# Query-state products of four heads at a time in a fused attention and two-layer kernel

## What was changed

Heads 4 to 7 write the other half of the partitions than before. The query-state products and the score-value products are made in the order 0, 1, 4, 5, 2, 3, 6, 7. The output now takes the first 256 columns of two neighbouring banks, and the state update lies behind it in the second of them (for the fourth chunk, in a bank of its scores). The copy of the output on ScalarE waits for the state as well, except for the fourth and the last chunk. The rows of the first dense layer's weights that belong to heads 4 to 7 are swapped to match, by loading each slice with four transfers in place of one.

```diff
+H2 = H // 2
+WLOAD = 64
+ORDER = (0, 1, 4, 5, 2, 3, 6, 7)
...
         def out_bank(n):
-            return n % 2 if n < LEAD else 6
+            return 6 - 6 * (n % 2) if n < LEAD else 6
...
-        def state_bank(n):
-            return 6 if n < LEAD else 7
+        def out_of(b):
+            return psum[:, b:b + 2, 0:2 * P]
+        def state_of(n):
+            if isinstance(n, int) and n == LEAD - 1:
+                return psum[:, score_bank(n), 0:PAIRS * D]
+            at = out_bank(n) + 1 if isinstance(n, int) else 7
+            return psum[:, at, 2 * P:2 * P + PAIRS * D]
...
-                sp.dma_start(wd_raw[:, bass.ds(f, 1), :].rearrange("p a b -> p (a b)"), w_dense[f]).then_inc(s_wd[r], 16)
+                for to, of, cols in ((0, 0, slice(0, 2 * P)), (0, D, slice(2 * P, DM)), (D, 0, slice(2 * P, DM)), (0, 0, slice(DM, 2 * DM))):
+                    rows = P if to == of else D
+                    sp.dma_start(wd_raw[to:to + rows, bass.ds(f, 1), cols].rearrange("p a b -> p (a b)"),
+                                 w_dense[f, of:of + rows, cols]).then_inc(s_wd[r], 16)
...
-            def attn(n, b):
+            def attn(n, b, shared=False):
                 act.wait_ge(s_o, n + 3)
-                nc.scalar.activation(x_rows(n, 0), bank(b), ACT.Copy).then_inc(s_xh, 1)
+                if shared:
+                    act.wait_ge(s_st, n + 2)
+                nc.scalar.activation(by_halves(x_rows(n, 0)), out_of(b), ACT.Copy).then_inc(s_xh, 1)
...
                 def o(h):
-                    return psum[(h % 2) * D:(h % 2 + 1) * D, b, (h // 2) * P:(h // 2 + 1) * P]
+                    side, pair = (h + h // H2) % 2, h // 2
+                    return psum[side * D:(side + 1) * D, b + pair // 2, (pair % 2) * P:(pair % 2 + 1) * P]
...
-                for h in range(0 if first else H):
+                for h in () if first else ORDER:
                     rows = slice((h % 2) * D, (h % 2 + 1) * D)
-                    nc.tensor.matmul(o(h), state[rows, h // 2, :], q_dec[rows, u, h // 2, :], start=(h < 2), stop=False,
+                    nc.tensor.matmul(o(h), state[rows, h // 2, :], q_dec[rows, u, h // 2, :], start=(h % H2 < 2), stop=False,
                                      skip_group_check=True)
...
-                for h in range(H):
-                    mm = nc.tensor.matmul(o(h), kv_of(slot)[:, 1, h * D:(h + 1) * D], probs[:, u, h, :], start=(first and h < 2),
+                for h in ORDER:
+                    mm = nc.tensor.matmul(o(h), kv_of(slot)[:, 1, h * D:(h + 1) * D], probs[:, u, h, :], start=(first and h % H2 < 2),
                                           stop=True, skip_group_check=True)
...
             pe.wait_ge(s_st, LEAD + 1)
+            pe.wait_ge(s_xl, LEAD + 1)
             scores(LEAD, 0, 16 * (LEAD // 2), 6)
```

More of the change, by code:

```diff
@@ L261, in out_bank, with by_halves @@
         def out_bank(n):
-            return n % 2 if n < LEAD else 6
+            return 6 - 6 * (n % 2) if n < LEAD else 6
         def score_bank(n):
             return (4 - 2 * (n % 2)) if n < LEAD else 6
-        def state_bank(n):
-            return 6 if n < LEAD else 7
+        def out_of(b):
[5 more added lines that the diff above has]
+            return psum[:, at, 2 * P:2 * P + PAIRS * D]
+        def by_halves(x):
+            return x.rearrange("p (a n) -> p a n", a=2)
         T_PS, MISC = 6, 7
@@ L449, in _ @@
                 for f in (2 * u + 2, 2 * u + 3):
-                    dense_slice(f, f % WSEM, 16 * (f // WSEM) if f >= WSEM else None)
+                    dense_slice(f, f % WSEM, WLOAD * (f // WSEM) if f >= WSEM else None)
             with sp.Fori(3, 5) as m:
                 next_chunk(m * 2, 0, m * 2 - 2)
-                dense_slice(m * 4 - 6, 2, 16 * (m - 2))
-                dense_slice(m * 4 - 5, 3, 16 * (m - 2))
+                dense_slice(m * 4 - 6, 2, WLOAD * (m - 2))
+                dense_slice(m * 4 - 5, 3, WLOAD * (m - 2))
                 next_chunk(m * 2 + 1, 1, m * 2 - 1)
-                dense_slice(m * 4 - 4, 0, 16 * (m - 1))
-                dense_slice(m * 4 - 3, 1, 16 * (m - 1))
+                dense_slice(m * 4 - 4, 0, WLOAD * (m - 1))
+                dense_slice(m * 4 - 3, 1, WLOAD * (m - 1))
             next_chunk(CHUNKS - 2, 0, CHUNKS - 4)
             for f in range(FC1 - 2, FC1):
-                dense_slice(f, f % WSEM, 16 * (f // WSEM))
+                dense_slice(f, f % WSEM, WLOAD * (f // WSEM))
             next_chunk(CHUNKS - 1, 1, CHUNKS - 3)
@@ L755, in _ @@
             for n in range(LEAD - 1):
-                attn(n, out_bank(n))
-            act.wait_ge(s_wd[0], 16)
+                attn(n, out_bank(n), shared=True)
+            act.wait_ge(s_wd[0], WLOAD)
             split_in(0, 0, 0, False)
             split_out(0, 0, 0, False)
-            act.wait_ge(s_wd[1], 16)
+            act.wait_ge(s_wd[1], WLOAD)
             split_in(1, 1, 1, False)
@@ L805, in chunk_pair @@
                     if not last or r < 2:
-                        act.wait_ge(s_wd[(r + 2) % WSEM], 16 * (m + (r + 2) // WSEM - 1))
+                        act.wait_ge(s_wd[(r + 2) % WSEM], WLOAD * (m + (r + 2) // WSEM - 1))
                     split_in(n + 2, (m * 4 + (r - 6)) % FC1, r % 2)
@@ L809, in chunk_pair @@
                     if r % 2:
-                        attn(m * 2 + r // 2, 6)
+                        attn(m * 2 + r // 2, 6, shared=not (last and r == 3))
             chunk_pair(2, first=True)
@@ L973, in finish @@
                 elif first:
-                    nc.vector.tensor_copy(state[:].rearrange("p a b -> p (a b)"), bank(sb_)[:, 0:PAIRS * D]).then_inc(s_st, 1)
+                    nc.vector.tensor_copy(state[:].rearrange("p a b -> p (a b)"), sb_).then_inc(s_st, 1)
                 elif not last:
-                    nc.vector.tensor_tensor(state[:].rearrange("p a b -> p (a b)"), bank(sb_)[:, 0:PAIRS * D],
+                    nc.vector.tensor_tensor(state[:].rearrange("p a b -> p (a b)"), sb_,
                                             state_dec[:].rearrange("p a b -> p (a b)"), ALU.add).then_inc(s_st, 1)
                 dve.wait_ge(s_xh, n + 1)
-                nc.vector.tensor_tensor(x_rows(n, 1), bank(b), x_rows(n, 0).bitcast(F32),
+                nc.vector.tensor_tensor(by_halves(x_rows(n, 1)), out_of(b), by_halves(x_rows(n, 0)).bitcast(F32),
                                         ALU.subtract).then_inc(s_xl, 1)
@@ L995, in _ @@
                     scale(n + 1, (n + 1) % 2, score_bank(n + 1))
-                finish(n, out_bank(n), state_bank(n), first=(n == 0))
+                finish(n, out_bank(n), state_of(n), first=(n == 0))
             def leaky(n, r):
@@ L1160, in chunk_pair @@
                     leaky(n + 1, 1)
-                    finish(c, 6, 7, reset=reset and u == 1, last=last and u == 1)
+                    finish(c, 6, state_of(c), reset=reset and u == 1, last=last and u == 1)
             chunk_pair(2, reset=True)
@@ L1329, in scores, with attend @@
                         mm.then_inc(s_sc, 1)
-            def attend(n, u, slot, loaded, b, sb_, first=False, last=False):
+            def attend(n, u, slot, loaded, b, first=False, last=False, shared=True):
                 def o(h):
-                    return psum[(h % 2) * D:(h % 2 + 1) * D, b, (h // 2) * P:(h // 2 + 1) * P]
+                    side, pair = (h + h // H2) % 2, h // 2
+                    return psum[side * D:(side + 1) * D, b + pair // 2, (pair % 2) * P:(pair % 2 + 1) * P]
                 pe.wait_ge(s_xl, n + 1)
@@ L1337, in attend @@
                 pe.wait_ge(s_st, n + 1)
-                if b >= 6:
+                if shared:
                     pe.wait_ge(s_pr, 2 * n + 2)
                 pe.sem_inc(s_pass, 1)
-                for h in range(0 if first else H):
+                for h in () if first else ORDER:
                     rows = slice((h % 2) * D, (h % 2 + 1) * D)
-                    nc.tensor.matmul(o(h), state[rows, h // 2, :], q_dec[rows, u, h // 2, :], start=(h < 2), stop=False,
+                    nc.tensor.matmul(o(h), state[rows, h // 2, :], q_dec[rows, u, h // 2, :], start=(h % H2 < 2), stop=False,
                                      skip_group_check=True)
@@ L1354, in attend @@
                 for h in range(H):
-                    mm = nc.tensor.matmul(psum[(h % 2) * D:(h % 2 + 1) * D, sb_, (h // 2) * D:(h // 2 + 1) * D],
+                    mm = nc.tensor.matmul(state_of(n)[(h % 2) * D:(h % 2 + 1) * D, (h // 2) * D:(h // 2 + 1) * D],
                                           k_dec[:, u, h, :], kv_of(slot)[:, 1, h * D:(h + 1) * D], start=(h < 2), stop=True,
@@ L1374, in _ @@
                     warm(WARM[1])
-                attend(n, n % 2, n, 16, out_bank(n), state_bank(n), first=(n == 0))
+                attend(n, n % 2, n, 16, out_bank(n), first=(n == 0), shared=False)
             pe.wait_ge(s_chain, 5)
@@ L1495, in chunk_pair @@
                     layer2(n, 0, first=(first and u == 0))
```

(2 more changed lines are left out.)

## The computation

```python
# q, k, v: (2, 8, 768, 64); lam: (8,)
for b in range(nb):                                   # blocks along the sequence
    intra = einsum('bhic,bhjc->bhij', qb, kb) * Dmask
    intra = einsum('bhij,bhjd->bhid', intra, vb)
    inter = einsum('bhid,bhde->bhie', qb * lam_pow, kv_state)
    out[:, :, sl] = intra + inter
    kv_state = lam_block * kv_state + einsum('bhsd,bhse->bhde', kb * rev_pow, vb)
x = out.transpose(0, 2, 1, 3).reshape(1536, 512)      # tokens x (head, dim)
x = leaky_relu(x @ w_in, 0.01) @ w_out                # 512 -> 2048 -> 512
# then: each token goes to one of 8 experts, 512 -> 1024 -> 512, times its gate
```

## The kernel as it stood

| what | value |
|---|---|
| time, median of three runs | 503.13 us |
| profiled execution: time / span | 503.72 / 502.0 us |
| TensorE busy, share of the span | 484.4 us, 96% |
| ScalarE, VectorE, GpSimd busy | 36%, 39%, 41% |
| TensorE's share of the chain that ended last | 91% |

### Its profile

The page is one execution under the profiler, slowest core; times in us unless marked ns, Lnnn a source line. Parts: engine busy times, 40 slices in busy tenths (PEclk is TensorE's granted clock), DMA queues, the critical chain, the costliest instruction groups (busy, mean ns, idle before and its releaser), DMA issues.

```text
span 502.0 us, 8649 instructions
## 1 busy us (share of the span) xinstructions
PE 484.4 (96%) x2878; PEld 390.1 (78%) x2879; DVE 195.0 (39%) x416; ACT 181.1 (36%) x309; POOL 205.5 (41%) x222
## 2 busy tenths in 40 slices
PE   7799999999999999999999999999998999999993
PEld 6678888878887888887788888878886888888850
DVE  3533333343344722222572266667422293222210
ACT  1143433433344434444534455632222282222210
POOL 3776555446424356454444664413211152211000
PEclk9999999999999999999999999999999999999998
DMA  5974333442003080000650000041277738211100
GB/s 183 394 283 166 130 119 118 142 167 53 1 2 84 11 325 0 0 0 0 189 230 0 2 0 0 21 109 41 72 254 278 251 105 268 88 42 42 42 1 22
DMA packets 27898, 53.16 MB, mean 106 GB/s; under 512 B 8167, under 2 KB 15983, under 8 KB 27872
## 3 DMA queue, kind: packets, MB, share of 16 engines
q1 hardware_dynamic: 22448, 46.03, 27.0%
q0 software_dynamic: 2544, 6.77, 3.9%
q10 hardware_dynamic: 2880, 0.02, 0.3%
HBM read 46.40 MB, written 6.61 MB: 106 GB/s over the span
## 4 chain that ended last, share of the span: by engine, by line
PE 91%; DMA 4%; DVE 1%; issue 1%; ACT 1%; POOL 0%; SPq 0%; POOLq 0%; ACTq 0%; DVEq 0%
PE psum L1385 9%; PE psum L1393 9%; PE psum L1387 9%; PE psum L1395 9%; PE psum L1386 9%; PE psum L1394 8%; PE psum L1456 4%; PE psum L1476 4%; PE psum L1458 4%; PE psum L1478 4%; PE psum L1457 4%; PE psum L1477 4%; PE psum L1348 2%; PE psum L1343 2%; PE psum L1326 2%; PE psum L1466 2%
## 5 line engine op out<-in xcount | busy, mean ns | idle before, releaser
L592 POOL TENSOR_TENSOR wi_lo<-wd_raw,wi_hi 128x512 fp32r<-128x512 f32 x48 | 62.1, 1294 | 138.2 <-ACT wi_hi L748 138.1
L1385 PE MATMUL psum<-xT,wi_lo 128*128 128x512 f32 x192 | 76.6, 399 | 0.0
L1393 PE MATMUL psum<-act_lo,wo_hi 128*128 128x512 f32 x192 | 75.6, 394 | 0.4 <-DVE act_lo L1003 0.4
L1387 PE MATMUL psum<-xT,wi_hi 128*128 128x512 f32 x192 | 74.9, 390 | 0.0
L1386 PE MATMUL psum<-xT,wi_hi 128*128 128x512 f32 x192 | 74.8, 390 | 0.0
L1395 PE MATMUL psum<-act_hi,wo_hi 128*128 128x512 f32 x192 | 74.8, 389 | 0.0
L1394 PE MATMUL psum<-act_hi,wo_lo 128*128 128x512 f32 x192 | 74.7, 389 | 0.0
L1000 DVE SCALAR_TENSOR_TENSOR act_f<-psum,act_f 128x512 f32<-128x512 f32 x48 | 33.1, 690 | 96.3 <-ACT act_f L766 96.0
L766 ACT ACTIVATE act_f<-psum 128x512 f32<-128x512 f32 x48 | 28.6, 597 | 97.4 <-PE psum L1387 94.3
L597 POOL TENSOR_TENSOR wo_lo<-wd_raw,wo_hi 128x512 fp32r<-128x512 f32 x48 | 61.9, 1290 | 2.0 <-ACT wo_hi L753 2.0
L1003 DVE TENSOR_TENSOR act_lo<-act_f,act_hi 128x512 fp32r<-128x512 f32 x48 | 33.7, 702 | 33.6 <-ACT act_hi L768 33.6
(11 more groups left out here) (207 smaller groups left out, 705.6 us busy)
## 6 DMA issues: line engine op xcount, KB each, us to landing
we_raw<-w_exp SPq DMA_DIRECT2D x40, 512.0 KB, 4.6
wd_raw<-w_dense SPq DMA_DIRECT2D x16, 512.0 KB, 6.1
qk_in<-attn_qk SPq DMA_DIRECT2D x10, 512.0 KB, 3.4
kv_in<-attn_kv SPq DMA_DIRECT2D x10, 512.0 KB, 3.4
x_d<-x_r SPq DMA_DIRECT2D x12, 256.0 KB, 4.1
qk_more<-attn_qk SPq DMA_DIRECT2D x2, 512.0 KB, 7.3
kv_more<-attn_kv SPq DMA_DIRECT2D x2, 512.0 KB, 8.5
decay_mask<-pow_d SPq DMA_DIRECT2D x2, 256.0 KB, 3.9
```

The source lines that it names most:

```text
L592: nc.gpsimd.tensor_tensor(wi_lo[:, r, :], dense_raw(f, 0), wi_hi[:, r, :].bitcast(F32), ALU.subtract).then_inc(s_wil, 1)
L1385: nc.tensor.matmul(h, w_lo, hi, start=(c == 0), stop=False)
L1387: mm = nc.tensor.matmul(h, w_hi, hi, start=False, stop=(c == DC - 1))
L1393: nc.tensor.matmul(bank(ACC + c), hi, act_lo[:, r, :], start=first, stop=False)
```

## Measured

The edit saved 0.75% of the run time.

The changed kernel takes 500.9 us (median of 20 runs) beside 503.68 us for the kernel before (20 runs on the same chips). The ratio is 0.9925, with a 95% interval of 0.9904 to 0.9947: 3.8 us less, between 2.7 and 4.8. The two medians alone differ by 2.8 us, inside that interval; what follows goes by the ratio. The profiled execution has a span of 499.2 us, against 502.0 before.

What follows compares the result with a forecast made beforehand. TensorE was taken to bound the attention. Gains of 4.0 us in eight dense-pair chunks and 1.0 us in three ahead, less 1.0 us for score-value products, gave 503.1 - 4.0 = 499.1 us, range 496.8 to 502.3.

Steps and rivals of the forecast that it cites:

- the 1% that was thought likeliest: Whole kernel: a time within 1% of before, chance 0.61; faster by over 1% had 0.33, slower by over 1% 0.06.
- TensorE bounds the chunks: Attention chunks inside the dense pair: TensorE runs without a gap, so 0.5 us less in each of eight gives 4.0 us.
- four quarters overlap: Query-state products: four array quarters run at once, inferred from the router's tail, 54 ns per instruction in four column groups.
- The size of that term: State products in the dense pair: from 1.03 to about 0.52 us per chunk, 8 x 0.5 = 4.0 us less.
- the chunks done ahead: Three chunks ahead of the gapless stretch: 1.0 of 1.5 us gained, as TensorE and ScalarE's copy wait for VectorE's state.
- The half microsecond that was taken off the 1.5 us: Three chunks ahead of the gapless stretch: deducted for TensorE's 0.44 us wait for VectorE's state and ScalarE's copy waiting too.
- The step that failed: Score-value products: neighbouring heads on one half stop alternating, losing a tenth of 1.0 us, about 1 us over twelve chunks.
- the four transfers per slice cost nothing: Loads of the dense weights: four transfers per slice run ahead of need, so nothing was counted for them.

## Review

### Why the prediction was right, and where its terms were not

The main cause: four heads' query-state products run at once where two did. The trace shows four matmuls starting together every 109 ns instead of two, and the group went from 1.02 to 0.60 us in each of eleven chunks. With the places alone put back the group took 1.02 us again and the kernel, in the larger of two measurements, 504.03 us beside 504.06 us before; with the layout, order and wait alone it took 503.5 us. The kernel as changed took 500.9 us, against a forecast of 499.1 with a range of 496.8 to 502.3, and 0.75% less than before, inside the 1% that was thought likeliest. Part of that closeness is luck: the terms of the sum were off in both directions.

- That TensorE bounds the chunks, so that time off its group comes off the kernel, held. The chunks in the dense pair moved from 14.94 to 14.53 us apart, 8 x 0.42 = 3.4 us. With the state products made twice they were 14.95 us apart, and the kernel took 4.2 us more than the changed one.
- That four quarters overlap was inferred from four column groups in the last part of the kernel, 54 ns per instruction of 256 columns. It held: 109 ns from wave to wave with four as with two.
- The size of that term was too large. The prediction halved the whole group, 1.03 to 0.52 us, and counted 4.0 us for eight chunks; measured was 0.42 us each, 3.4 us in all. What halves is only the stream: 8 waves of 109 ns became 4. The other 0.15 us of 1.02 stay: the gap from the first to the second wave is 160 ns, not 109, and about 0.1 us passes behind the last wave before the next kind of product starts. A second set of state products behind the first cost 0.44 us where the first cost 0.60, which shows the same split. The Trainium skill, TensorEngine Tiling (Array Packing), Key Properties, says that a change of tiling mode drains TensorE, while tiles of one mode work independently. The trace agrees: the fixed 0.16 us is paid once per group and not by the second set, which has the same mode.
- For the chunks done ahead, 1.0 of 1.5 us was expected, since TensorE also waits there for VectorE's state and ScalarE's copy now comes later. The first dense product came 1.33 us earlier (29.22 to 27.89 us), but only 0.85 us of it are two faster groups. The other 0.48 us came from a load of queries and keys that landed at about 20.0 us instead of 20.5. The half microsecond that was taken off the 1.5 us went at another place than named: the first group's 0.42 us went into TensorE's wait for that load (0.44 us), while the wait for VectorE's state cost 0.44 us before and after and took nothing from the gain. So the size was near, 0.85 beside 1.0, and the reason for it was wrong. ScalarE's later copy is not on this trace's chain. It can be: in the trace with the state products back in the order of heads 0 to 7 the chain runs through that copy between 17 and 22 us, and the first dense product still came at 28.26 us.
- The step that failed: that heads 1 and 4, 5 and 2, 3 and 6, as neighbours on the same half, would make the score-value products lose a tenth of their time, 1 us in all. In the chain of every chunk inside the dense pair they took 1.02 us, before and after. Two things were missed. First, the new order still takes the heads in pairs with one on each half (0 and 1, 4 and 5, 2 and 3, 6 and 7), so that even products held strictly in their order would fit into eight waves of two, as before; this is argued from the order, and no run here made such a group with its pairs broken. Second, in this kernel a product that waits for its part of the array does not hold up those behind it: with the state products in the old order 0 to 7, where heads 2 and 3 wait for the quarters of 0 and 1, four still ran at once, the group took 0.61 us and the kernel 500.07 us.
- That the four transfers per slice cost nothing held: alone in the kernel before, 503.29 us, ratio 0.9997.

The errors cancelled: the terms that the change itself brought measure 3.4 + 0.85, about 4.2 us, the forecast had 4.0 + 1.0 - 1.0 = 4.0. The timed difference is 3.8 us (2.7 to 4.8), and 4.2 lies in it. The two profiled executions are 4.7 us apart at the start of the expert part (327.67 to 323.00 us), with the 0.48 us of the load among them, and then 1.8 us are lost. From the first expert product to the mixed tiles the traces of seven kernels took 149.6 to 153.3 us (before 151.4, changed 153.3, state products twice 149.6, old order 152.5), though none changed anything there. In the changed kernel's trace most of the loss lies where TensorE waited 1.1 us for VectorE behind a load of token numbers that took 4.3 us. That this part varies is shown; that the changed kernel is on average a little worse off there is neither shown nor excluded. The single result of 506.07 us (ratio 1.0056) with the places put back is not explained either; 14 further runs of the same kernel did not repeat it.

### What to carry to other kernels

Products with a contraction of 64 and 64 output rows fill a quarter of the array; where a group alternates over only two quarters, moving half of the outputs to the other half of the partitions lets four run at once, and the swap can be undone in the load of the next weights, here at no cost that could be measured. Count the gain from the starts of the waves: the stream is halved, and a fixed part stays, here 0.16 us per group. Ahead of a wait for something else, such as a load, a faster group saves nothing: look there for what ends the wait. Where rows of one short stage carry the gain, compare landmarks along both traces, since a later stage with a spread of several microseconds can hide half of it in one pair of executions.

### What the runs showed of the hardware

- Products of different quarters overlapped without loss: 109 ns from wave to wave with two and with four at a time, for 128 columns of 32-bit data.
- In the two orders tried, the order of the instructions did not matter within a group of eight heads (0.60 and 0.61 us). With the heads in the order 0 to 7 the third and fourth matmul of the group started 27 and 34 ns after the first; these must be heads 4 and 5, as heads 2 and 3 need the quarters of 0 and 1. The Trainium skill, TensorE: Matmul & The Clock Gate, What overlaps and what doesn't, has matmuls start and end strictly in program order; the starts here do not agree, and the measurement decides. By that rule the old order would have needed six waves of 109 ns in place of four and given back about 0.2 of the 0.42 us per chunk (an estimate); it gave back 0.01.
- A group that followed one of another tile shape paid a fixed 0.16 us: 160 ns in place of 109 from its first wave to its second, and about 0.1 us behind its last. A second group of the same shape paid none of it (0.44 us beside 0.60).
- The new layout has heads that share a half but come from different row halves in two banks. Heads 0 and 1 come from different row halves too and write one bank, on different partitions, in every kernel here, and they started 7 ns apart. The Trainium skill, TensorEngine Tiling (Array Packing), PSUM Pressure, says that different row tiles cannot use one bank at the same time; these pairs do not agree, and the measurement decides for outputs on different partitions. For outputs on the same partitions no run here shows it, since no kernel here put two such heads in one bank.
